# The addition to the row sums on VectorE instead of GpSimd, and each score product in four squares

## The chip, the cores and the metric

The kernel runs on one core of a Trainium2 chip. A core has five engines that each work through a queue of their own in order: TensorE (matrix products, PE in the rows, with its weight loads listed as PEld), VectorE (DVE), ScalarE (ACT), GpSimd (POOL) and SyncE (SP, which issues most transfers). They wait for each other on semaphores. The metric is the device time of one execution in microseconds (us); lower is better.

## What is computed

Three steps follow each other: attention that keeps only the 32 largest scores of each row, a dense layer pair with ELU, and a mixture of 8 experts of which each token takes one. Cut to what matters:

```python
# q, k, v: (4, 8, 576, 64)
scores = scale * np.matmul(q, k.transpose(0, 1, 3, 2))
kth = np.partition(scores, -32, axis=-1)[..., -32:-31]
scores = np.where(scores >= kth, scores, -1e9)
attn = np.exp(scores - scores.max(-1, keepdims=True))
attn = attn / (attn.sum(-1, keepdims=True) + 1e-09)
x = (attn @ v) laid out as (2304, 512)

h = x @ w_in                                  # (512, 2048)
x = np.where(h > 0, h, np.exp(np.minimum(h, 0)) - 1) @ w_out

# each token: gate by cosine similarity to 8 expert vectors, then the best expert alone
out[t] = gate[t] * (np.maximum(x[t] @ w1[e], 0) @ w2[e])
```

The change touches two places of the attention: the product that makes the scores, and the `+ 1e-09` on the row sums.

## The kernel before

The attention is cut into 144 tiles `T` of 128 query rows by 576 keys. A unit is one batch, one pair of heads and one block of the sequence (rows 0 to 255, or 256 to 575). A unit of the first block has 4 tiles in 2 groups (a group is the same 128 rows for both heads of the pair), one of the second block has 5 tiles in 3 groups; the third group holds the last 64 rows of both heads in one tile. There are 80 groups `G` in all. The tiles go through a software pipeline written out by hand: every engine runs the same loop over slots `s`, and in slot `s` each engine does one step of a tile that is a fixed number of slots old.

- TensorE in slot `s`: the reciprocals of a finished group turned (`turn_rec`, L674), scores of a coming group for keys 0 to 287 (`score(G, 0)`, L659), a piece of the dense layers (`mlp`, L714 and L723), the probabilities of tile `s-4` turned (`turn`, L667 and L668), scores for keys 288 to 575 (`score(G, 1)`), a second piece of the dense layers, and the product with `v` (`weigh`, L692) where a group ends.
- ScalarE: copies of the scores out of the accumulators (L964), `expo` of tile `s-3` (L979), which also makes the row sum `rowsum`, `drop` of tile `s-2` (L971), the casts `x_h` (L1004), copies of the turned probabilities (L988), and in the first slots casts of `w_in` (`win_h`, L1050).
- VectorE: the search for the 32nd largest value of each row (MAX8 and MATCH_REPLACE, L1227 and L1236, on `larger_of` and `smaller_of`), `larger` (L1223), `reciprocal` (L1269), and `normalise` (L1280 and the lines behind it), which writes `x_f`.
- GpSimd: `total` (L483), `both_halves` and `smaller` (L501, L508), `mask` (L543), `widen` (L490, L493), and after them `x_l` (L476) and in the first slots `win_l` (L514).

The row sums pass through these hands: ScalarE's `expo` writes `rowsum`; GpSimd's `total` adds 1e-9 at the head of its slot; VectorE's `reciprocal` waits for that; GpSimd's `widen` at the end of the slot waits for the reciprocal and spreads it over 128 columns; TensorE turns it in the next slot.

The scores: for a group, `score` issues one product for each head. The stationary operand is a 64 x 128 slice of `q_t` (head 0 in partitions 0 to 63, head 1 in 64 to 127), the moving operand 64 x 288 of `k_t`, and each head has an accumulator bank of its own, `sc[n % 2]`. The product is float32, and the trace shows each float32 product as two records of a weight load and a matrix product. What is called a score block below are the two products of one call of `score`, so 4 records. The third group of a unit uses another operand (`q_diag`, L651) and one product of full size.

`weigh` (L692) has products of another cut: 128 partitions deep and 64 columns of `vals` wide, one head to accumulator partitions 0 to 63 and the other to 64 to 127, in turn, ten in a row.

The dense layers of a batch are spread over the slots from slot 25 on; before that TensorE has the attention alone. Behind the last slot come the rest of the last batch's dense layers, the routing, and the expert loop.

Of the kernel before, what the change touches and what calls it, by code (L numbers as in the profile page):

```python
# [5 lines left out]
ALU = mybir.AluOpType  # L6
# [13 lines left out]
def attention_moe_program(nc, q, k, v, w_in, w_out, emb, tau, w1, w2, out):  # L20
# [43 lines left out]
    with ctx:  # L64
# [3 lines left out]
        def sem(name):  # L68
            return ctx.enter_context(nc.semaphore(name))
# [117 lines left out]
        mlp_free = [sem("mlp_free0"), sem("mlp_free1")]  # L187
        elu_neg, elu_exp = sem("elu_neg"), sem("elu_exp")
        logits_done, logits_out = sem("logits_done"), sem("logits_out")
        g_done, sum_done = sem("g_done"), sem("sum_done")  # L190
        row_ready, x2_out = sem("row_ready"), sem("x2_out")
        dve_step = sem("dve_step")
        emb_sq, emb_scaled, emb_tr, emb_ready = sem("emb_sq"), sem("emb_scaled"), sem("emb_tr"), sem("emb_ready")
# [275 lines left out]
        def _(pool):  # L469
# [6 lines left out]
                pool.tensor_tensor(x_l[blk][:, j * n:(j + 1) * n], x_f[:, 0:n], x_h[blk][:, j * n:(j + 1) * n].bitcast(F32),  # L476
                                   ALU.subtract).then_inc(xl_done, 1)

            def total(G):

                sums_ = rowsum[:, G % 2, 0:2 if whole(G) else 1]
                wait(pool, exp_done, last_of(G) + 1)
                pool.tensor_scalar(sums_, sums_, 1e-9, 1.0, ALU.add, ALU.mult).then_inc(sum_done, 1)  # L483

            def widen(G):

                wait(pool, rec_done, G + 1)
# [57 lines left out]
            both_halves(0)  # L545
            smaller(0)
            for s in range(END):
                if 0 <= s - 4 < NT and ends_group(s - 4):
                    total(group_of(s - 4))
                if s + 1 < NT:  # L550
                    both_halves(s + 1)
                    smaller(s + 1)
                if 0 <= s - 2 < NT:
                    mask(s - 2)
                if 0 <= s - 4 < NT and ends_group(s - 4):
                    widen(group_of(s - 4))
                if whole_in(s) is not None:
                    split_x(whole_in(s))
                for c, i in pieces_in(s):
                    split_w_in(c, i)  # L560
# [54 lines left out]
        def _(pe):  # L615
# [22 lines left out]
            def score(G, hf):  # L638

                u, g_ = place(G, GPU)  # L640
                b, blk, j = unit(u)
                T = first_of(G)
                if hf == 0:

                    wait(pe, prep_evac, ahead(u, PPU) + (3 if blk == 0 else 1 if g_ < 2 else 2))
                keys = slice(hf * HS, (hf + 1) * HS)
                if g_ == 2:
                    n = score_at(G, hf, 0)
                    wait(pe, sc_evac, n - 1)
                    wait(pe, larger_done, T)  # L650
                    pe.matmul(sc[n % 2][:, 0:HS], q_diag[:, :], k_t[:, j, keys],  # L651
                              start=True, stop=True).then_inc(sc_half, 1)
                    return
                for hh in range(2):
                    n = score_at(G, hf, hh)
                    of = slice(hh * D, (hh + 1) * D)
                    wait(pe, sc_evac, n - 1)
                    wait(pe, larger_done, T - 1 + hh if hf == 0 else 0)
                    pe.matmul(sc[n % 2][:, 0:HS], q_t[of, u % 2, g_ * P:(g_ + 1) * P], k_t[of, j, keys],  # L659
                              start=True, stop=True).then_inc(sc_half, 1)  # L660

            def turn(T):

# [515 lines left out]
        def _(dve):  # L1179
# [84 lines left out]
            def heads_in(G):  # L1264
                return slice(0, 2 if whole(G) else 1)

            def reciprocal(G):
                wait(dve, sum_done, G + 1)
                dve.reciprocal(rowrec[:, G % 2, heads_in(G)], rowsum[:, G % 2, heads_in(G)]).then_inc(rec_done, 1)  # L1269

            def normalise(G):
# [14 lines left out]
            def slot(s):  # L1286
# [9 lines left out]
                if s + 1 < NT and starts_group(s + 1):  # L1296
                    larger(s + 1)
                if summed is not None:
                    reciprocal(summed)
                if old is not None:  # L1300
                    chain.until(("without", old, 0, 1))
                    eight(old, 0, 2)
                if new is not None:
                    wait(dve, folded, new + 1)
                    without(new, 0, 0)
# [322 lines left out]
```

## Time and profile before

| what | value |
|---|---|
| time, median of 3 runs | 1219.2 us (1217.15 to 1220.05) |
| the profiled execution's own time | 1218.86 us |
| its span, first to last instruction | 1217.1 us |
| mean granted TensorE clock | 0.967 |
| TensorE busy | 1137.3 us (93%) |
| VectorE busy | 916.3 us (75%) |
| ScalarE busy | 732.7 us (60%) |
| GpSimd busy | 563.0 us (46%) |

Of the profiled execution 1.76 us lie outside its span. A busy share is the time in which at least one instruction of the engine ran. Rows of the timeline give start, duration, engine, line, operation, what is written and read, the number of instructions merged into the row, and in brackets how long the engine had been idle and what ended that. "Granted clock" is the share of TensorE's full 2.4 GHz: 0.5 is 1.2 GHz.

### The profile page before, as it was taken

How to read it: one execution, taken by the hardware profiler on the slowest of the kernel's cores; microseconds unless marked ns; L12 is line 12 of the kernel's file. 1: busy time of each engine (PE TensorE's matmuls, PEld its weight loads, DVE VectorE, ACT ScalarE, POOL GpSimd, SP SyncE). 2: the span in 40 equal slices, each digit the busy share in tenths (PEclk: the TensorE clock that was granted, in tenths of full speed). 3: DMA queues.
4: the chain of work that ended last, by engine and by line, in shares of the span. 5: the costliest groups of instructions: out<-in, count | busy, mean ns of one | idle time of the engine just before them, and what ended most of it. 6: DMA issues, size and time to landing. Idle time of an engine off the chain costs nothing. (4 is left out here: it accounts for less than half of the span.)

```text
span 1217.1 us, 23909 instructions
## 1 busy us (share of the span) xinstructions
PE 1137.3 (93%) x7271; PEld 901.5 (74%) x7271; DVE 916.3 (75%) x3405; ACT 732.7 (60%) x1720; POOL 563.0 (46%) x768
## 2 busy tenths in 40 slices
PE   4667799999999999999999999999999999999997
PEld 2444587787678788767877876788887788888886
DVE  4989999889998988998898899886148565436351
ACT  3666677577668667766766866775353354436341
POOL 3787856545655654666555566564000112121211
PEclk9766799999999999999999999999999999999999
DMA  6410011110001111000111100000052166235411
GB/s 220 119 41 12 6 25 26 25 42 7 12 16 38 25 26 45 9 8 15 38 25 34 39 7 7 22 8 2 18 208 85 52 235 235 100 144 187 163 35 40
DMA packets 80356, 73.00 MB, mean 60 GB/s; under 512 B 60454, under 2 KB 60454, under 8 KB 79728
## 3 DMA queue, kind: packets, MB, share of 16 engines
q1 hardware_dynamic: 74096, 56.13, 14.7%
q0 software_dynamic: 3520, 10.75, 2.6%
q10 hardware_dynamic: 2624, 4.72, 1.1%
q8 instruction: 54, 0.88, 0.3%
q14 instruction: 62, 0.51, 0.1%
HBM read 62.14 MB, written 10.22 MB: 59 GB/s over the span
## 5 line engine op out<-in xcount | busy, mean ns | idle before, releaser
L543 POOL TENSOR_TENSOR probs<-scores,probs 128x576 f32<-128x576 f32 x144 | 204.0, 1417 | 256.4 <-ACT probs L971 256.3
L723 PE MATMUL mlp<-g,wout 128*128 128x320 f32 (+1 forms) x1024 | 278.6, 414 | 1.5 <-issue 1.2
L1227 DVE MAX8 top<-larger_of 128x8 f32<-128x288 f32 x576 | 246.0, 448 | 1.4
L723 PEld LDWEIGHTS mlp<-g,wout 128*128 128x128 f32 x1024 | 186.4, 191 | 65.3 <-issue 24.7
L1236 DVE MATCH_REPLACE8 larger_of<-top,larger_of 128x288 f32<-128x288 f32 x432 | 189.2, 443 | 0.0
L714 PE MATMUL mlp<-x_h,win_h 128*128 128x256 f32 (+1 forms) x512 | 163.4, 319 | 10.4 <-ACT mlp L1038 5.2
L964 ACT COPY scores<-sc 128x288 f32<-128x288 f32 x288 | 103.3, 404 | 84.8 <-PE sc L659 69.6
L714 PE MATMUL mlp<-x_h,win_l 128*128 128x256 f32 (+1 forms) x512 | 151.8, 296 | 0.0
L714 PE MATMUL mlp<-x_l,win_h 128*128 128x256 f32 (+1 forms) x512 | 151.6, 296 | 0.0
L501 POOL TENSOR_TENSOR smaller_of<-scores 128x288 int32<-128x288 int32 x144 | 115.0, 799 | 38.0 <-ACT scores L964 18.3
L1227 DVE MAX8 top<-smaller_of 128x8 f32<-128x288 f32 x288 | 131.7, 457 | 0.0
L508 POOL TENSOR_TENSOR smaller_of<-smaller_of,larger_of 128x288 int32<-128x288 int32 x144 | 115.1, 799 | 17.4 <-DVE larger_of L1223 6.7
L692 PE MATMUL pv_ps<-probs_t,vals 128*64 128x128 f32 (+3 forms) x1600 | 105.5, 282 | 18.8 <-ACT probs_t L988 9.4
L714 PEld LDWEIGHTS mlp<-x_h,win_h 128*128 128x128 f32 x512 | 97.7, 191 | 32.6 <-issue 20.9
L659 PE MATMUL sc<-k_t,q_t 64*128 64x288 f32 x512 | 114.0, 503 | 7.5 <-DVE larger_of L1223 3.4
L692 PEld LDWEIGHTS pv_ps<-probs_t,vals 128*64 128x64 f32 (+1 forms) x1600 | 86.8, 146 | 43.3 <-issue 28.7
L979 ACT ACTIVATE probs<-probs,negmax 128x576 f32<-128x576 f32 x144 | 112.6, 782 | 1.8 <-POOL probs L543 1.6
L971 ACT ACTIVATE probs<-scores,thr 128x576 f32<-128x576 f32 x144 | 112.1, 778 | 0.1
L988 ACT COPY probs_t<-tp 128x640 f32<-128x640 f32 x144 | 98.5, 684 | 21.5 <-PE tp L668 20.4
L1343 DVE SCALAR_TENSOR_TENSOR g<-g,mlp 128x256 f32<-128x256 f32 (+1 forms) x128 | 57.4, 449 | 65.5 <-ACT g L1027 65.1
L667 PE MATMUL tp<-ident,probs 128*128 128x128 f32 x576 | 94.1, 289 | 8.7 <-ACT probs_t L988 8.7
L1125 ACT ACTIVATE h_rows<-sc 128x512 f32<-128x512 f32 x42 | 25.1, 597 | 125.9 <-PE sc L843 125.9
(232 smaller groups left out, 2180.9 us busy)
## 6 DMA issues: line engine op xcount, KB each, us to landing
w_exp<-in_moe_w SPq DMA_DIRECT2D x16, 2048.0 KB, 14.1
raw_q<-in_q SPq DMA_DIRECT2D x64, 64.0 KB, 2.0
raw_k<-in_k SPq DMA_DIRECT2D x32, 128.0 KB, 2.3
vals<-in_v SPq DMA_DIRECT2D x32, 128.0 KB, 2.4
g<-in_moe_w_in SPq DMA_DIRECT2D x4, 1024.0 KB, 5.2
wout<-in_moe_w_out SPq DMA_DIRECT2D x1, 4096.0 KB, 14.3
x_rows<-g ACTq DMA_DIRECT2D x12, 256.0 KB, 2.0
x_rows<-g ACTq DMA_DIRECT2D x8, 192.0 KB, 2.1
```

Source lines behind the costliest of these rows:

```text
L501: pool.tensor_tensor(smaller_of[:, T % 2, :].bitcast(I32), s_[:, 0:HS], s_[:, HS:S], ALU.add).then_inc(summed_up, 1)
L508: pool.tensor_tensor(m_, m_, larger_of[:, T % 4, :].bitcast(I32), ALU.subtract).then_inc(folded, 1)
L543: pool.tensor_tensor(pr, scores[:, T % NSC, :], pr, ALU.subtract).then_inc(mask_done, 1)
L659: pe.matmul(sc[n % 2][:, 0:HS], q_t[of, u % 2, g_ * P:(g_ + 1) * P], k_t[of, j, keys], start=True, stop=True).then_inc(sc_half, 1)
L692: mm = pe.matmul(pv_ps[of, 0:n], vals[rows_, j, c, of], probs_t[rows_, buf, at:at + n], start=(c == 0), stop=(c == NCH - 1))
L714: mm = pe.matmul(mlp_ps[bank_][:, 0:NB[blk]], wp[:, c, i * P:(i + 1) * P], xp[blk][:, c * NB[blk]:(c + 1) * NB[blk]], start=(k_ == 1), sto ...
L723: mm = pe.matmul(mlp_ps[bank_][:, 0:NB[blk]], wout[:, c, i * P:(i + 1) * P], g[:, c * NB[blk]:(c + 1) * NB[blk]], start=(c == 0), stop=(c ...
L964: act.copy(scores[:, T % NSC, hf * HS:(hf + 1) * HS], sc[n % 2][:, 0:HS]).then_inc(sc_evac, 1)
L971: act.activation(probs[:, T % 3, 0:S], scores[:, T % NSC, :], ACT.Relu, bias=thr[:, T % 2, 1:2], scale=-BIG).then_inc(dropped, 1)
L979: act.activation(probs[:, T % 3, 0:S], probs[:, T % 3, 0:S], ACT.Exp, bias=negmax[:, T % 3:T % 3 + 1], scale=SCALE, accum_out=rowsum[:, G ...
L1227: ins = dve.max(ranks(T, half, 8 * r, 8 * r + 8), folds(T, half))
L1236: chain.mark(dve.match_replace(out=w_, in_to_replace=ranks(T, half, 8 * r, 8 * r + 8), in_values=w_, imm_value=NEG), ("without", T, half, r))
```

## The change

It has two parts. `total` goes from GpSimd's queue to VectorE's: VectorE now waits for ScalarE's `expo` itself, does the addition where the reciprocal stood, then one MAX8, and then the reciprocal. And each score product is issued as two products with 64 columns of `q_t` each, so that a head's result comes as two squares of the accumulator's partitions (0 to 63 and 64 to 127), and a score block has four products; the semaphore is raised by the second of a head.

```diff
@@ gpsimd
-            def total(G):
-
-                sums_ = rowsum[:, G % 2, 0:2 if whole(G) else 1]
-                wait(pool, exp_done, last_of(G) + 1)
-                pool.tensor_scalar(sums_, sums_, 1e-9, 1.0, ALU.add, ALU.mult).then_inc(sum_done, 1)
...
             for s in range(END):
-                if 0 <= s - 4 < NT and ends_group(s - 4):
-                    total(group_of(s - 4))
                 if s + 1 < NT:
                     both_halves(s + 1)
                     smaller(s + 1)
@@ tensor, score
                     wait(pe, sc_evac, n - 1)
                     wait(pe, larger_done, T - 1 + hh if hf == 0 else 0)
-                    pe.matmul(sc[n % 2][:, 0:HS], q_t[of, u % 2, g_ * P:(g_ + 1) * P], k_t[of, j, keys],
-                              start=True, stop=True).then_inc(sc_half, 1)
+
+                    for at in range(0, P, D):
+                        mm = pe.matmul(sc[n % 2][at:at + D, 0:HS], q_t[of, u % 2, g_ * P + at:g_ * P + at + D],
+                                       k_t[of, j, keys], start=True, stop=True)
+                    mm.then_inc(sc_half, 1)
@@ vector
+            def total(G):
+                sums_ = rowsum[:, G % 2, heads_in(G)]
+                wait(dve, exp_done, last_of(G) + 1)
+                chain.mark(dve.tensor_scalar(sums_, sums_, 1e-9, 1.0, ALU.add, ALU.mult), ("total", G))
+
             def reciprocal(G):
-                wait(dve, sum_done, G + 1)
+                chain.until(("total", G))
                 dve.reciprocal(rowrec[:, G % 2, heads_in(G)], rowsum[:, G % 2, heads_in(G)]).then_inc(rec_done, 1)
@@ vector, slot
                 if summed is not None:
-                    reciprocal(summed)
+                    total(summed)
                 if old is not None:
                     chain.until(("without", old, 0, 1))
                     eight(old, 0, 2)
+                if summed is not None:
+                    reciprocal(summed)
```

On VectorE, a slot in which a group's sums are finished, before the dense layers have begun (`rowsum` and `rowrec` are the sums and their reciprocals). Before:

```order
L1227 MAX top<-larger_of 128x8 [waits larger_done]
L1236 MATCH_REPLACE larger_of<-top,larger_of 128x288 [waits dve_step]
L1223 TENSOR_TENSOR larger_of<-scores,sc 128x288 [waits sc_evac]
L1269 RECIPROCAL rowrec<-rowsum 128x2 [waits sum_done]
L1227 MAX top<-larger_of 128x8 [waits dve_step]
L1236 MATCH_REPLACE larger_of<-top,larger_of 128x288 [waits dve_step,folded]
```

After:

```order
L1222 MAX top<-larger_of 128x8 [waits larger_done]
L1231 MATCH_REPLACE larger_of<-top,larger_of 128x288 [waits dve_step]
L1218 TENSOR_TENSOR larger_of<-scores,sc 128x288 [waits sc_evac]
L1265 TENSOR_SCALAR rowsum<-rowsum 128x2 [waits exp_done]
L1222 MAX top<-larger_of 128x8 [waits dve_step]
L1269 RECIPROCAL rowrec<-rowsum 128x2 [waits dve_step]
L1231 MATCH_REPLACE larger_of<-top,larger_of 128x288 [waits dve_step,folded]
```

The wait for GpSimd (`sum_done`) is gone, the wait for ScalarE (`exp_done`) stands in its place on the addition, and the reciprocal comes one MAX8 later.

On GpSimd, the end of a unit in the same stage, from the low half of `x` to the next weight piece. Before:

```order
L476 TENSOR_TENSOR x_l<-x_f,x_h 128x256 [waits xh_done]
L514 TENSOR_TENSOR win_l<-g,win_h 128x256 [waits win_hs]
L483 TENSOR_SCALAR rowsum<-rowsum 128x2 [waits exp_done]
L501 TENSOR_TENSOR smaller_of<-scores 128x288 [waits ranked,sc_evac]
L508 TENSOR_TENSOR smaller_of<-smaller_of,larger_of 128x288 [waits larger_done,summed_up]
L543 TENSOR_TENSOR probs<-scores,probs 128x576 [waits dropped]
L490 COPY rec_b<-rowrec 128x128 [waits rec_turned,rec_done]
```

After:

```order
L476 TENSOR_TENSOR x_l<-x_f,x_h 128x256 [waits xh_done]
L508 TENSOR_TENSOR win_l<-g,win_h 128x256 [waits win_hs]
L495 TENSOR_TENSOR smaller_of<-scores 128x288 [waits ranked,sc_evac]
L502 TENSOR_TENSOR smaller_of<-smaller_of,larger_of 128x288 [waits larger_done,summed_up]
L537 TENSOR_TENSOR probs<-scores,probs 128x576 [waits dropped]
L484 COPY rec_b<-rowrec 128x128 [waits rec_turned,rec_done]
```

The addition stood behind `x_l` and `win_l`, which wait for ScalarE; now nothing stands between them and the next tile's work.

On TensorE, two score blocks in the stage where the dense layers (here L723, later L718) fill the queue. Before:

```order
L659 MATMUL sc<-k_t,q_t 128x288 [waits larger_done,sc_evac,prep_evac]
L659 MATMUL sc<-k_t,q_t 128x288 [waits larger_done,sc_evac]
L723 MATMUL mlp<-g,wout 128x256 x4
L667 MATMUL tp<-ident,probs 128x128 [waits pt_evac,exp_done]
L667 MATMUL tp<-ident,probs 128x128 x3
L668 MATMUL tp<-ident,probs 96x128
L659 MATMUL sc<-k_t,q_t 128x288 [waits sc_evac] x2
```

After:

```order
L653 MATMUL sc<-k_t,q_t 64x288 [waits larger_done,sc_evac,prep_evac]
L653 MATMUL sc<-k_t,q_t 64x288
L653 MATMUL sc<-k_t,q_t 64x288 [waits larger_done,sc_evac]
L653 MATMUL sc<-k_t,q_t 64x288
L718 MATMUL mlp<-g,wout 128x256 x4
L662 MATMUL tp<-ident,probs 128x128 [waits pt_evac,exp_done]
L662 MATMUL tp<-ident,probs 128x128 x3
L663 MATMUL tp<-ident,probs 96x128
L653 MATMUL sc<-k_t,q_t 64x288 [waits sc_evac]
L653 MATMUL sc<-k_t,q_t 64x288
L653 MATMUL sc<-k_t,q_t 64x288 [waits sc_evac]
L653 MATMUL sc<-k_t,q_t 64x288
```

Each head's one product of 128 result rows has become two of 64; the second needs no wait of its own, and the order of everything else stays.

## Rows read from the trace of the kernel before

**Rows 1.** Windows by stage: length, busy time and count by engine, granted clock, DMA share, GB/s.
```profile
0.00:37.00 37.00, 13.96 (x43) 6.91 (x44) 20.11 (x81) 15.07 (x33) 16.87 (x61) 1.00 0.75 229
37.00:153.00 116.00, 84.19 (x465) 55.88 (x466) 105.78 (x443) 74.83 (x188) 91.64 (x119) 0.69 0.11 31
153.00:868.00 715.00, 699.72 (x5098) 560.46 (x5098) 616.62 (x2517) 491.90 (x1209) 407.23 (x520) 1.00 0.09 22
868.00:1217.00 349.00, 339.42 (x1670) 278.27 (x1668) 173.85 (x366) 150.87 (x290) 47.24 (x68) 0.99 0.36 130
```

**Rows 2.** Longest wait of TensorE from 153 to 868 us: total, times, longest.
```profile
PE mlp L714 <- DVE g L1343: 5.1, 5, 1.4
```

**Rows 3.** Waits from 37 to 153 us, two of the list.
```profile
DVE rowrec L1269 <- POOL rowsum L483: 8.2, 8, 1.7
...
ACT x_h L1004 <- DVE x_f L1280: 3.0, 4, 1.1
```

**Rows 4.** Timeline around 107 us, where VectorE waits for `total`.
```profile
105.87 0.40 ACT L1004 CAST x_h<-x_f 128x256 fp32r<-128x256 f32 x1 [0.28 <-DVE x_f L1280]
...
107.20 0.46 DVE L1223 TENSOR_TENSOR larger_of<-scores,sc 128x288 f32<-128x288 f32 x1 [0.58 <-ACT scores L964]
...
108.66 0.19 POOL L483 TENSOR_SCALAR rowsum<-rowsum 128x2 f32<-128x2 f32 x1
...
108.88 0.17 DVE L1269 RECIPROCAL rowrec<-rowsum 128x2 f32<-128x2 f32 x1 [1.23 <-POOL rowsum L483]
...
110.55 1.40 POOL L543 TENSOR_TENSOR probs<-scores,probs 128x576 f32<-128x576 f32 x1
```

**Rows 5.** Timeline of ScalarE: the row sum that this addition takes is written.
```profile
104.55 0.20 ACT L979 ACTIVATION_READ_ACCUMULATOR probs<-probs,negmax 128x1 f32 x1
```

**Rows 6.** Timeline around 129 us: the last such wait before the dense layers.
```profile
129.49 0.19 POOL L483 TENSOR_SCALAR rowsum<-rowsum 128x2 f32<-128x2 f32 x1
129.72 0.17 DVE L1269 RECIPROCAL rowrec<-rowsum 128x2 f32<-128x2 f32 x1 [1.67 <-POOL rowsum L483]
```

**Rows 7.** Timeline of TensorE at 47 and at 144 us: two waits.
```profile
47.07 0.46 PE L674 MATMUL pv_ps<-ident,rec_b 128*128 128x128 f32 x1 [0.27 <-POOL rec_b L490]
...
144.12 0.72 PE L659 MATMUL sc<-k_t,q_t 64*128 64x288 f32 x2 [1.29 <-DVE larger_of L1223]
```

**Rows 8.** Timeline of VectorE: a small operation and the instruction behind it.
```profile
120.94 0.15 DVE L1243 TENSOR_SCALAR negmax<-top 128x1 f32<-128x1 f32 x1
121.00 0.09 DVE L1236 MATCH_VALUE_LOAD smaller_of<-top,smaller_of 128x8 f32 x1
```

**Rows 9.** Weight loads of a score block and of what follows, at full clock.
```profile
507.59 0.30 PEld L659 LDWEIGHTS sc<-k_t,q_t 64*128 64x128 f32 x4
508.28 0.30 PEld L723 LDWEIGHTS mlp<-g,wout 128*128 128x128 f32 x2 [0.39 <-issue]
```

**Rows 10.** Weight loads of two lines, 153 to 868 us: count, ns min/median/max.
```profile
L659 PEld LDWEIGHTS sc<-k_t,q_t x408: 182/184/187, 154.5 to 814.1; 64*128 64x128 f32 x136
...
L692 PEld LDWEIGHTS pv_ps<-probs_t,vals x1380: 132/137/139, 159.7 to 857.3; 128*64 128x64 f32 x158, 96*64 96x64 f32 x40
```

**Rows 11.** The first two loads of a score block, and of a `weigh` block.
```profile
507.59 0.19 PEld L659 LDWEIGHTS sc<-k_t,q_t 64*128 64x128 f32 x2
...
261.80 0.14 PEld L692 LDWEIGHTS pv_ps<-probs_t,vals 128*64 128x64 f32 x2 [0.19 <-issue]
```

**Rows 12.** A whole `weigh` block, and eight steady records of 256 columns (start, us, what).
```profile
261.80 1.07 PEld L692 LDWEIGHTS pv_ps<-probs_t,vals 128*64 128x64 f32 x20 [0.19 <-issue]
263.04 0.14 PEld L674 LDWEIGHTS pv_ps<-ident,rec_b 128*128 128x128 f32 x1 [0.17 <-issue]
...
828.87 1.73 PE mlp L723 x8
```

**Rows 13.** The same two loads from 0 to 153 us, where the clock is mostly half.
```profile
L659 PEld LDWEIGHTS sc<-k_t,q_t x104: 182/285/335, 14.8 to 145.6; 64*128 64x128 f32 x104
...
L692 PEld LDWEIGHTS pv_ps<-probs_t,vals x220: 132/227/232, 45.2 to 148.7; 128*64 128x64 f32 x88, 96*64 96x64 f32 x22
```

More of the change, by code:

```diff
@@ L189, in attention_moe_program @@
         logits_done, logits_out = sem("logits_done"), sem("logits_out")
-        g_done, sum_done = sem("g_done"), sem("sum_done")
+        g_done = sem("g_done")
         row_ready, x2_out = sem("row_ready"), sem("x2_out")
```

## The prediction

> **What bounds the kernel now.** I read the windows by stage first [rows 1]. From 153 to 868 us TensorE is busy 699.7 of 715 us at a granted clock of 1.00 (2.4 GHz), and it is the bound: its longest wait for another engine totals 5.1 us [rows 2]. VectorE is busy 616.6 us there and has room. From 868 us on TensorE is busy 339.4 of 349 us, with work that the change does not touch. From 37 to 153 us it is otherwise: TensorE is busy 84 of 116 us at a mean clock of 0.69, VectorE 105.8 of 116. The list of waits for that stage names VectorE's wait for GpSimd's addition, 8.2 us in 8 times [rows 3]. So the two parts of the change meet two stages: the addition matters before 153 us, the squares matter where TensorE is the bound. A microsecond won before the dense layers start shifts all that follows.
>
> **The addition.** Look at one of the eight waits [rows 4]. VectorE has ended `larger` at 107.66 and waits 1.23 us for GpSimd's addition, which starts at 108.66. The row sum that it adds to was complete at 104.75 [rows 5]: the addition was late only because it stood in GpSimd's queue behind `win_l`, and that behind ScalarE's casts. After the change VectorE waits for ScalarE alone, which was ready 2.9 us before, so this wait goes and no wait takes its place on that instruction. Cost on VectorE: one small operation. Such an operation lasts 0.15 us, but the next one starts 0.06 us after it [rows 8], so 0.06 us each for 80 groups, 4.8 us in all. Most groups lie where TensorE is the bound and cost nothing as long as VectorE keeps its 98 us of room there [rows 1]; about four lie where VectorE alone sets the pace (109 to 144 us), 0.25 us. The reciprocal now comes one MAX8 later, some 0.4 us; `widen`, which waits for it, is reached by GpSimd only behind the mask, which ran from 110.55 to 111.95 when the reciprocal had begun at 108.88 [rows 4], so this is covered; without the cover it would be 0.4 us for each group, 80 x 0.4 = 32 us. GpSimd loses 0.19 us of work per group.
>
> What is next late? Not all 8.2 us can be won, since VectorE is in a ring: its `x_f` lets ScalarE go on (`x_h`, `probs_t`, `scores`), and the scores let VectorE's `larger` go on, which waits 0.58 us just before the reciprocal [rows 4]. ScalarE in turn waits for TensorE's scores and TensorE for ScalarE's `probs_t`. That second ring runs nearly without slack once per two slots, and what it loses to VectorE is what ScalarE waits for `x_f`: 3.0 us in 4 times [rows 3]. That I take as the gain up to 127 us. To it come 0.27 us that TensorE waits for the spread reciprocals at 47 us [rows 7], since GpSimd gets there earlier by its 0.19 us and a gap. Then from 109 us to the first product of the dense layers at 149.2 VectorE is alone on the path, with one more wait of 1.67 us [rows 6]; of this 1.3 us can be used, because at 144.12 TensorE had waited 1.29 us for VectorE [rows 7] and then becomes the late one itself. And the score blocks on the ring at half clock get shorter: the load of 128 columns lasts up to 335 ns there, that of 64 columns up to 232 [rows 13], so 0.09 us for each of about six blocks, 0.5 us. Sum: 3.0 + 0.3 + 1.3 + 0.5 - 0.25 = 4.8 us. Bounds: nothing if the second ring turns out to set the pace by itself, 8.2 us if every wait goes without a successor. I take 4.0 us, near the sum and below it, because each removed wait can leave a small one behind that this trace cannot show.
>
> **The squares.** A score block takes 0.69 us from its first load to the next engine mode's first load [rows 9]. How much of that is streaming? Eight records of 256 columns take 1.73 us when nothing interrupts [rows 12], 0.216 each, so a record of 288 columns takes 0.243 us. The four records of a block would need 0.97 us one after another; they fit in 0.69 with a load and a tail, so the two heads, which use different partitions of the array, run at once. The first load is not hidden: nothing streams while it runs. It lasts 182 ns for 128 columns, while the loads of `weigh`, with 64 columns, last 132 ns [rows 10]: 0.050 us less. Against that stand two more products in the block. The start of a second, parallel one costs about 7 ns: the first two loads together cover 0.19 us where one lasts 0.182, and in `weigh` 0.14 where one lasts 0.132 [rows 10, 11]. Two more are 0.014 us. New block: 0.69 - 0.050 + 0.014 = 0.65 us, if all four stream at once. The 408 records from 153 us on [rows 10] are 102 blocks, and TensorE is the bound: 102 x 0.036 = 3.7 us.
>
> Do four stream at once? `weigh` shows it for two neighbours in columns over the same rows: 20 records of 128 columns (0.108 us each) would take 2.16 us in a row and the block took 1.24 [rows 12]. The score block shows it for two neighbours in rows. No row shows both together, but each accumulator partition and each operand partition then serves two streams, which each of the two cases has already shown. I therefore take it as the likely case.
>
> The Trainium skill, page "TensorE: Matmul & The Clock Gate", Part 3, speaks against this part: it says that a weight load overlaps running products only where the row group differs, and two squares of one head share theirs. The trace does not bear that out for columns: the second load of `weigh` starts within 10 ns of the first over the same 128 rows [rows 11]. By that rule the squares of a head would go one after the other, which is the first slower rival.
>
> **The sum.** Against the profiled execution's 1218.86 us (span 1217.1 and 1.76 around it): 1218.86 - 4.0 - 3.7 = 1211.2 us. The median of the runs shown is 0.3 us above that execution, which I neglect.
>
> **The rivals.**
> - The second ring (ScalarE and TensorE) already sets the pace before 149 us, and the waits of VectorE only move from the reciprocal to `larger`. For it: ScalarE's waits for `x_f` are short, 3.0 us against 8.2; against it: they are there. Only the squares gain: 1218.9 - 3.7 = 1215.2 us.
> - The squares' loads bring nothing, because the first load of a square is not shorter at 64 rows, and the two further starts remain: 102 x 0.014 = +1.4 us, so 1218.9 - 4.0 + 1.4 = 1216.3 us. With both of these together about 1219.
> - Every wait for the addition is won: 1218.9 - 8.2 - 3.7 = 1207.0 us.
> - Slower, first: the two squares of a head stream one after the other. Each block then holds two records more in a row, 0.49 us: 102 x (0.49 - 0.036) = 46, so 1218.9 - 4.0 + 46 = 1261 us.
> - Slower, second: the four first loads go one behind the other although the streams overlap. By the difference of the two loads [rows 10] 64 columns cost 0.050 us, so the last square starts 0.15 us after the first instead of 0.02, and the block takes 0.79 us: 0.10 more than now, 102 x 0.10 = 10, so 1218.9 - 4.0 + 10 = 1225 us. Any such mechanism turns the whole change into a loss from 7.7 / 102 = 0.075 us per block on.
>
> **How the numbers follow.** Chances: forecast 0.45; all waits won 0.04; ring binds 0.17; squares bring nothing 0.12; both 0.09; serial squares 0.07; serial loads 0.06. The forecast is the likeliest, 1211.2. The range goes from 1207.0 (all waits won) to 1217.5, which takes in the ring (1215.2) and the idle squares (1216.3) and leaves out 0.22. A change of 0.2% is 2.4 us, about what a measurement of this kernel can tell from none. Faster by more than that: 0.45 + 0.04 + 0.17 + two thirds of 0.12 = 0.74. Within it: 0.04 + 0.08 = 0.12. Slower: 0.07 + 0.06 + 0.01 = 0.14.
>
> **What would show it.** In the changed profile a score block's first load should last about 132 ns and the next mode's load should start 0.65 us after it, with the four products of a block overlapping; 1.14 us would mean serial squares, 0.79 serial loads. The wait of the reciprocal for GpSimd must be gone and no wait for ScalarE of more than some tenths stand on the addition; ScalarE's 3.0 us of waits for `x_f` should shrink, and the first product of the dense layers should start near 145 us instead of 149.2. If it starts near 149 while `larger` waits longer, the ring was the bound. From there to the last score block the time should be 3.7 us shorter. The forecast is wrong altogether if the half-clock stretches before 153 us move so that TensorE's part of the ring grows.

## The result and the profile after

| | before | after |
|---|---|---|
| time, median of 11 runs each | 1218.27 us (1217.15 to 1220.66) | 1215.03 us (1213.76 to 1216.97) |
| ratio after to before | | 0.9973, 95% interval 0.9964 to 0.9981 |
| the profiled execution | 1218.86 us | 1214.19 us |
| its first `mlp` product of the dense layers starts at | 149.20 us | 144.90 us |
| from there to the last `weigh` product | 708.20 us | 711.15 us |
| from there to the end | 359.71 us | 356.38 us |

The changed kernel is faster by 3.2 us. I had forecast 7.7. The time lies in the range and the sign is right, but the sum is not, and the table says where. The ratio here and below is that of the means. The start of the dense layers moved as forecast, to "near 145". The stretch behind it, which should have become 3.7 us shorter, became 2.95 us longer. And 3.3 us of the difference between the two profiles lie in the last stage, which the change does not touch.

Windows of the profile after, the stages of [rows 1] (the borders moved with the dense layers); columns as there:

```profile
0.00:37.00 37.00, 13.50 (x67) 5.78 (x68) 20.18 (x82) 15.24 (x33) 16.84 (x61) 1.00 0.75 229
37.00:149.00 112.00, 79.22 (x564) 50.32 (x564) 107.97 (x453) 74.39 (x188) 88.82 (x108) 0.74 0.12 32
149.00:860.00 711.00, 690.25 (x5448) 544.49 (x5445) 635.40 (x2585) 487.96 (x1200) 391.96 (x451) 1.00 0.09 22
860.00:1212.00 352.00, 341.95 (x1711) 282.04 (x1710) 175.08 (x368) 154.05 (x299) 47.13 (x68) 0.99 0.36 130
```

The borders of these windows and of [rows 1] cut off different work. From the first `mlp` product to the last `weigh` product exactly, first the profile before, then the one after:

```profile
149.20:857.40 708.20, 693.76 (x5054) 555.13 (x5055) 618.95 (x2529) 489.02 (x1202) 408.80 (x522) 1.00 0.09 21
```

```profile
144.90:856.05 711.15, 690.40 (x5461) 544.66 (x5463) 639.05 (x2601) 488.64 (x1202) 393.92 (x453) 1.00 0.09 22
```

TensorE works 3.4 us less and stands idle 20.8 us instead of 14.4. VectorE, third busy figure of each row, rose from 619.0 to 639.1 us, 20.1 us for some 70 additions that I had put at 0.06 us each.

**The squares, as forecast.** Weight loads of one score block and of what follows, timeline of the profile after, the counterpart of [rows 9]:

```profile
505.41 0.21 PEld L653 LDWEIGHTS sc<-k_t,q_t 64*64 64x64 f32 x8
506.06 1.38 PEld L718 LDWEIGHTS mlp<-g,wout 128*128 128x128 f32 x6 [0.44 <-issue]
```

Eight loads, those of the four squares of a block (two for each product of before), fit into 0.21 us, and the next mode's first load starts 0.65 us after the first of them; before, that was 0.69. One after another, eight records of 288 columns would take 1.94 us (0.243 each, by [rows 12]), so the four products overlap. The loads last 132 ns, as those of `weigh` do [rows 10]. The line of the scores from 149 us on (count, ns min/median/max, first and last start):

```profile
L653 PEld LDWEIGHTS sc<-k_t,q_t x808: 128/132/134, 153.1 to 812.2; 64*64 64x64 f32 x162
```

**The start of the dense layers, as forecast.** TensorE, timeline of the profile after; 149.20 before:

```profile
144.90 0.36 PE L709 MATMUL mlp<-x_h,win_h 128*128 128x256 f32 x1
```

**What was not in the sum.** The addition on VectorE in the profile after (count, ns min/median/max):

```profile
L1265 DVE TENSOR_SCALAR rowsum<-rowsum x80: 143/262/1106, 42.4 to 845.8; 128x2 f32<-128x2 f32 x64, 128x1 f32<-128x1 f32 x16
```

An addition on 128 x 2 numbers takes up to 1.1 us. Timeline around one of the longest, VectorE and GpSimd alone:

```profile
219.12 0.44 DVE L1231 MATCH_REPLACE8 larger_of<-top,larger_of 128x288 f32<-128x288 f32 x1
219.15 1.41 POOL L537 TENSOR_TENSOR probs<-scores,probs 128x576 f32<-128x576 f32 x1 [3.71 <-ACT probs L966]
219.48 1.10 DVE L1265 TENSOR_SCALAR rowsum<-rowsum 128x2 f32<-128x2 f32 x1
220.49 0.45 DVE L1222 MAX8 top<-larger_of 128x8 f32<-128x288 f32 x1
```

GpSimd's mask runs from 219.15 to 220.56, and the addition ends at 220.58, not before. Of the 64 additions of two columns 55 began while a GpSimd instruction ran, and 54 of these ended 23 to 30 ns after it, whatever its length. The nine others lasted 157 to 166 ns. Seven microseconds on, the addition of a third group, which has one column:

```profile
225.88 0.80 POOL L495 TENSOR_TENSOR smaller_of<-scores 128x288 int32<-128x288 int32 x1
226.03 0.15 DVE L1265 TENSOR_SCALAR rowsum<-rowsum 128x1 f32<-128x1 f32 x1
226.10 0.45 DVE L1222 MAX8 top<-larger_of 128x8 f32<-128x288 f32 x1
```

Here GpSimd runs just as much, from 225.88 to 226.68, and the addition is over in 0.15 us. All 16 of one column last 143 to 154 ns, also the nine that began while a GpSimd instruction ran. So two columns wait for GpSimd and one does not. MAX8 and MATCH_REPLACE8 on 288 columns are not held either: all of them last 431 to 465 ns.

The Trainium skill states a rule of this kind. Its page "SBUF — State Buffer", section "Who interferes with whom", says that a `tensor_scalar` of VectorE in a two-port mode shares a port pair with GpSimd, and that whoever issues first has the pair for the whole instruction while the other is blocked; the page "VectorE: DVE Perf Modes", section "What auto-detection actually checks", says that an instruction takes that mode if its single source and its destination are in SBUF and their outermost non-unit dimensions are both even or equal. The durations above agree for two columns; of a single column that section says nothing, and there the runs decide. I had not weighed it, because the operation was so small.

TensorE's waits from 140 to 860 us in the profile after, the counterpart of [rows 2] (total us, times, longest):

```profile
PE mlp L709 <- DVE g L1345: 8.8, 11, 1.7
...
PE sc L653 <- DVE larger_of L1218: 1.5, 4, 0.4
```

8.8 us in 11 times for VectorE's `g`, where it had been 5.1 in 5.

**The clock before and at the start of the dense layers.** The first 3.7 us behind the start, in the profile before and in the one after:

```profile
149.20:152.90 3.70, 3.70 (x19) 3.69 (x19) 3.69 (x16) 1.16 (x4) 2.43 (x3) 0.50 0.01 2
```

```profile
144.90:148.60 3.70, 3.70 (x34) 3.57 (x38) 3.70 (x16) 1.40 (x4) 2.82 (x3) 1.00 0.02 7
```

The stage before begins at half clock and the one after at full clock, and such stretches, 0 to 3.7 us long, lie there in some profiles of the experiments too. Nor was the way to the start the same: from 37 us to it the mean granted clock was 0.70 before and 0.73 after. Two more profiles of the changed kernel (below) reached the start at 144.05 us with 0.78 and at 145.95 us with 0.69. So at the clock of before the start may come 3.3 us earlier rather than 4.3. Among the other kernels the start does not follow the clock so plainly (144.06 at 0.69, 146.41 at 0.72).

**The last stage.** Windows of 3.4 us, first the profile before, then the one after; the figure behind the busy times is the granted clock:

```profile
920.90:924.30 3.40, 3.40 (x9) 2.03 (x8) 3.26 (x9) 0.00 (x0) 0.30 (x1) 0.50 0.28 77
958.50:961.90 3.40, 3.40 (x9) 2.64 (x8) 0.75 (x1) 0.00 (x0) 0.56 (x1) 0.50 0.27 77
```

```profile
920.90:924.30 3.40, 3.40 (x17) 2.54 (x17) 3.16 (x9) 0.42 (x1) 0.00 (x0) 1.00 0.19 69
958.50:961.90 3.40, 3.37 (x22) 2.71 (x20) 0.31 (x1) 1.14 (x3) 1.12 (x2) 1.00 0.20 77
```

Before has two stretches at half clock there, after none. The time from the last `weigh` product to the end is 356.3 to 356.6 us in the six profiles without such a stretch, 357.8 to 358.3 in the six with one, and 359.7 and 359.9 in the two with two, so a stretch costs some 1.7 us, and two are the difference of the last row of the table. So the profiles differ by 4.67 us = 4.3 (start) - 2.95 (the long stage) + 3.3 (these stretches), and the last term is not the change's. Below I therefore compare, beside the medians, the start of the dense layers and the stage from there to the last `weigh` product, which these late stretches do not reach. Its first 57 to 60 us still depend on the clock and on how early they begin, so the tables give its late part too: from the 17th product of `turn_rec` (206.82 us in the profile before, 204.68 in the one after) to the same end. Of the 2.95 us by which the stage became longer, 2.15 lie ahead of that product and 0.8 behind it.

### The profile page after: what moved, and what is told of

The parts are those of the page before. It is cut to its first block and busy times, and to the rows that moved or that the text cites. A ratio compares the mean times of both kernels' runs of the same rounds, so it can differ in the third digit from the quotient of the medians.

```text
span 1212.4 us, 24933 instructions
## 1 busy us (share of the span) xinstructions
PE 1124.9 (93%) x7783; PEld 882.6 (73%) x7783; DVE 938.6 (77%) x3485; ACT 731.6 (60%) x1720; POOL 544.7 (45%) x688
## 3 DMA queue, kind: packets, MB, share of 16 engines
q1 hardware_dynamic: 74096, 56.13, 14.8%
## 5 line engine op out<-in xcount | busy, mean ns | idle before, releaser
L718 PE MATMUL mlp<-g,wout 128*128 128x320 f32 (+1 forms) x1024 | 277.0, 412 | 1.9 <-issue 1.4
L718 PEld LDWEIGHTS mlp<-g,wout 128*128 128x128 f32 x1024 | 185.9, 191 | 67.4 <-issue 26.3
L502 POOL TENSOR_TENSOR smaller_of<-smaller_of,larger_of 128x288 int32<-128x288 int32 x144 | 114.8, 798 | 20.2 <-DVE larger_of L1218 10.5
L653 PE MATMUL sc<-k_t,q_t 64*64 64x288 f32 x1024 | 107.5, 468 | 7.3 <-DVE larger_of L1218 3.2
```

The lines of the kernel that those rows point to most:

```text
L502: pool.tensor_tensor(m_, m_, larger_of[:, T % 4, :].bitcast(I32), ALU.subtract).then_inc(folded, 1)
L653: mm = pe.matmul(sc[n % 2][at:at + D, 0:HS], q_t[of, u % 2, g_ * P + at:g_ * P + at + D], k_t[of, j, keys], start=True, stop=True)
L718: mm = pe.matmul(mlp_ps[bank_][:, 0:NB[blk]], wout[:, c, i * P:(i + 1) * P], g[:, c * NB[blk]:(c + 1) * NB[blk]], start=(c == 0), stop=(c ...
```

## The experiments

The kernels ran in three groups, each beside the kernel before on the same chip (1218.22, 1218.42 and 1218.22 us). "Stage" is always the time from the first `mlp` product to the start of the last `weigh` product in the profile, "late" its part from the 17th product of `turn_rec` on. The theory under test, called A in the expectations: a two-column addition on VectorE is held by the running GpSimd instruction, and the time that VectorE loses there reaches TensorE. The rivals stand in the expectations beside it: above all that the addition costs because it lies in VectorE's chain, whatever its form.

| kernel | median us (range, runs) | ratio, 95% | start | stage | late | VectorE busy |
|---|---|---|---|---|---|---|
| before | 1218.27 | | 149.20 | 708.20 | 650.58 | 916.3 |
| changed | 1215.03 (1213.76 to 1216.97, 11) | 0.9973, 0.9964 to 0.9981 | 144.90 | 711.15 | 651.38 | 938.6 |
| squares only | 1215.87 (1212.78 to 1217.78, 12) | 0.9979, 0.9969 to 0.9989 | 149.21 | 705.42 | 647.99 | 915.9 |
| addition only | 1220.05 (1216.31 to 1221.84, 12) | 1.0007, 0.9995 to 1.0018 | 144.90 | 713.39 | 653.58 | 939.4 |
| by column | 1212.56 (1209.94 to 1214.89, 6) | 0.9957, 0.9941 to 0.9973 | 145.27 | 706.81 | 649.14 | 923.8 |
| no addition | 1211.65 (1208.73 to 1212.14, 6) | 0.9942, 0.9929 to 0.9955 | 144.23 | 706.09 | 647.87 | 917.3 |
| changed, again | 1213.46 (1213.11 to 1214.95, 5) | 0.9963, 0.9951 to 0.9976 | 144.05 | 711.22 | 651.44 | 938.2 |
| unrelated, two columns | 1214.75 (1213.95 to 1215.54, 6) | 0.9969, 0.9957 to 0.998 | 146.41 | 710.75 | 651.53 | 941.1 |
| unrelated, by column | 1211.26 (1209.48 to 1213.96, 6) | 0.9943, 0.993 to 0.9956 | 144.30 | 707.58 | 649.15 | 924.4 |
| reciprocal at once | 1214.87 (1213.31 to 1215.92, 7) | 0.997, 0.996 to 0.9981 | 145.21 | 709.69 | 651.12 | 929.8 |
| changed, third | 1215.12 (1212.99 to 1216.31, 9) | 0.9972, 0.996 to 0.9983 | 145.95 | 710.59 | 651.49 | 938.8 |
| by column, again | 1211.31 (1209.62 to 1212.63, 6) | 0.994, 0.9924 to 0.9956 | 144.45 | 707.43 | 649.17 | 923.8 |
| addition only, by column | 1215.91 (1212.53 to 1217.31, 12) | 0.9975, 0.9964 to 0.9987 | 144.06 | 709.18 | 651.33 | 923.8 |
| two tensors | 1214.99 (1213.23 to 1215.78, 10) | 0.9971, 0.996 to 0.9983 | 144.01 | 711.16 | 651.41 | 940.8 |

The late part repeats within 0.1 us: 651.38, 651.44 and 651.49 for the three profiles of the changed kernel, 649.14 and 649.17 for the two by column. The whole stage repeats less well (711.15, 711.22 and 710.59; 706.81 and 707.43).

### Each part alone

Squares only: the kernel before with this in `score`.

```diff
-                    pe.matmul(sc[n % 2][:, 0:HS], q_t[of, u % 2, g_ * P:(g_ + 1) * P], k_t[of, j, keys],
-                              start=True, stop=True).then_inc(sc_half, 1)
+                    for at in range(0, P, D):
+                        mm = pe.matmul(sc[n % 2][at:at + D, 0:HS], q_t[of, u % 2, g_ * P + at:g_ * P + at + D],
+                                       k_t[of, j, keys], start=True, stop=True)
+                    mm.then_inc(sc_half, 1)
```

> The kernel before with the four squares alone; the addition stays with GpSimd. Theory A (port): the changed kernel's VectorE is late because its addition over two columns stands still until the GpSimd instruction that is running has ended; the squares are innocent and gain 0.040 us for each of 102 blocks, so about 1214 us against 1218.3. Theory B (pace): TensorE, with shorter score blocks, runs into VectorE whatever the addition costs, and the squares' gain is given back in waits for VectorE's g: about 1217 us, with TensorE's waits for g well above 5.1 us.

The start stays at 149.21, and the stage is 2.8 us shorter. The 102 blocks, each 0.040 us shorter, would give 4.1; the late part alone is 2.6 us shorter. Some of it comes back, as TensorE waits longer for `g` (squares only, waits from 140 to 860 us):

```profile
PE mlp L717 <- DVE g L1346: 7.0, 6, 1.5
```

It was 5.1 [rows 2]. The median gain is 2.4 us, between the 1214 us of theory A and the 1217 of theory B. That the squares help is settled, and two other pairs of the table, each with the same form of the addition, agree: 2.1 to 2.2 us in the late part. It is somewhat less than forecast.

Addition only: the changed kernel with the one product of before.

> The kernel before with the addition on VectorE alone, and scores in two products as before. Theory A: the dense layers start some 4 us earlier, but the held additions put VectorE late by 19 us of busy time in the TensorE-bound stage and give 3 to 6 us of it back: 1216 to 1219 us. Theory B: the addition by itself costs little in that stage, because the TensorE blocks are not shorter: about 1214.5 us.

The half that should bring 4.0 us brings nothing, ratio 1.0007. Its start is 144.90, so 4.3 us are won there, and the stage is 5.2 us longer, 3.0 of them in the late part. Both halves of the reading hold: the wait is gone, and something else costs more than it gave. The median, 1220.05, lies a little above what I had expected of theory A. The twelve runs fall into two groups, four at 1216.3 to 1216.7 us and eight at 1219.2 to 1221.8; the profile is one of the first four and has no half-clock stretch in the last stage. No profile shows one of the eight.

### The form of the addition

By column: the changed kernel, with the addition as two operations of one column.

```diff
-                sums_ = rowsum[:, G % 2, heads_in(G)]
-                chain.mark(dve.tensor_scalar(sums_, sums_, 1e-9, 1.0, ALU.add, ALU.mult), ("total", G))
+                for h in range(2 if whole(G) else 1):
+                    sum_ = rowsum[:, G % 2, h:h + 1]
+                    chain.mark(dve.tensor_scalar(sum_, sum_, 1e-9, 1.0, ALU.add, ALU.mult), ("total", G))
```

> The changed kernel with the addition done column by column: two additions of 128x1 in place of one of 128x2, same result. Theory A: an addition over one column is not held (in the changed kernel the sixteen of 128x1 lasted 143 to 151 ns, those of 128x2 up to 1106), so VectorE's busy time falls by some 15 us although it has 64 instructions more, the waits for g shrink, and the time is about 1210 us. Theory B: nothing changes or it gets slower by the extra instructions: 1215 us or a little more.

The addition's line, by column (count, ns min/median/max):

```profile
L1266 DVE TENSOR_SCALAR rowsum<-rowsum x144: 141/144/154, 42.5 to 841.9; 128x1 f32<-128x1 f32 x144
```

144 instructions instead of 80, and none over 154 ns. VectorE is busy 14.8 us less than in the changed kernel, and the stage is 4.3 us shorter. More instructions cost less, which excludes their number as the cause. The median, 1212.56, lies between theory A's 1210 and theory B's 1215, 2.5 us off either; the durations and the stage decide for A.

No addition: in place of `total` VectorE only waits for the row sums.

```diff
             def reciprocal(G):
-                chain.until(("total", G))
...
                 if summed is not None:
-                    total(summed)
+                    wait(dve, exp_done, last_of(summed) + 1)
```

> The changed kernel without the addition of 1e-9 on the row sums (this part of the computation is left out): the reciprocal stands where it stands in the changed kernel and VectorE waits for ScalarE's exp before the MAX8. Theory A: as by column, less two small operations of 0.06 us: 1209 to 1210 us. Theory B: 1214.5 to 1215 us.

This is the floor: start 144.23, stage 706.09, median 1211.65 us (above the 1209 to 1210 of theory A). By column lies 0.7 to 1.3 us above it in the stage and 1.3 in the late part, the changed kernel 5.1 and 3.5.

### The operation, or its place in the chain

Both of these leave the addition out and issue in its place an operation whose result nothing reads, for 77 of the 80 groups, once as 128x2 and once as two of 128x1.

```diff
+                if summed < 77:
+                    chain.mark(dve.tensor_scalar(dve_tick[:, 0:2], ident[:, 0:2], 1e-9, 1.0, ALU.add, ALU.mult))
```

The other has `for h in range(2 if summed < 77 else 0)` and `[:, h:h + 1]` in both operands.

> The kernel without the addition on the row sums (that part of the computation is left out), with an unrelated addition of 128x2 in its place that nobody needs (for the first 77 groups). Theory A (held by GpSimd's running instruction): it is held as the real one was, VectorE's busy time rises by some 20 us and the time is that of the changed kernel, 1214 to 1215 us. Theory C (the chain exp, addition, reciprocal, spread is what costs): nobody waits for this addition, so it costs its 0.06 us: 1212 us.

> The same with two unrelated additions of 128x1 in place of the one of 128x2. Theory A: not held, about 1212.5 us, as the kernel by column. Theory C: as the run before, 1212 us. If the time is that of the 128x2 one under theory A (1214.5), it is the number of operations that costs and not the form.

The line of the unrelated operation, first with two columns, then by column:

```profile
L1300 DVE TENSOR_SCALAR dve_tick<-ident x77: 158/495/1102, 42.3 to 828.4; 128x2 f32<-128x2 f32 x77
```

```profile
L1300 DVE TENSOR_SCALAR dve_tick<-ident x154: 139/144/151, 42.4 to 822.9; 128x1 f32<-128x1 f32 x154
```

The operation that computes nothing of use costs what the real one cost (stage 710.75 against 711.15), and by column it costs what the real one does by column (707.58 against 706.81 and 707.43). The medians, 1214.75 and 1211.26 us, lie where theory A had them within 1.3 us; theory C had 1212 for both, which fails for the first. The chain from the sum to the reciprocal has no part in it; that rival fell. The changed kernel beside these two:

> The changed kernel itself, on the same chip as the three that follow. Both theories: 1215 us, as measured before (1213.8 to 1217.0).

Start 144.05 and stage 711.22: the stage repeats that of the first profile within 0.1 us, the start less well. The median, 1213.46 us, is lower than the 1215 expected.

### Is VectorE's spare time free?

The forecast rested on "as long as VectorE keeps its 98 us of room". This kernel is by column, but the reciprocal stands directly behind the additions, so that it waits for them to end instead of starting behind a MAX8 that covers it:

```diff
                 if summed is not None:
                     total(summed)
+                    reciprocal(summed)
                 if old is not None:
                     chain.until(("without", old, 0, 1))
                     eight(old, 0, 2)
-                if summed is not None:
-                    reciprocal(summed)
```

> The kernel by column with the reciprocal directly behind the additions, ahead of the MAX8. It waits for the additions' results, some 0.1 us per group on VectorE: 80 x 0.1 = 8 us of busy or waiting time. If VectorE's room in the TensorE-bound stage is real, 1212.6 us as by column; if it is as tight as theory A says, about 1 us slower, 1213.5.

Around 218.6 us of it (VectorE):

```profile
218.58 0.20 DVE L1266 TENSOR_SCALAR rowsum<-rowsum 128x1 f32<-128x1 f32 x2
218.82 0.17 DVE L1270 RECIPROCAL rowrec<-rowsum 128x2 f32<-128x2 f32 x1
218.90 0.44 DVE L1222 MAX8 top<-larger_of 128x8 f32<-128x288 f32 x1
```

Nothing here is long, and each group still costs VectorE some 0.08 us more (6.0 us of busy time in 80 groups), and the stage rises by 2.3 to 2.9 us against the two runs by column, the late part by 2.0. The median, 1214.87 us, is above both expectations. The room is not free. The same from the other pairs: the changed kernel has VectorE 14.8 us busier than by column and a stage 3.7 to 4.3 us longer; by column it is 6.5 us busier than with no addition and 0.7 to 1.3 us longer. Between a tenth and a half of what VectorE does more arrives in the stage, although it is idle over 70 us of it and TensorE is the bound. The ways differ. Between squares only and the changed kernel TensorE's waits for VectorE's `g` and `larger_of` in the stage grow from 7.3 to 10.5 us, 3.2 of the 5.7 us that lie between them; where the rest arises is not traced. Here the waits for `g` did not grow. A wait for ScalarE's copies of the scores appeared instead, which the list by column does not have (waits from 140 to 860 us):

```profile
PE sc L653 <- ACT scores L959: 1.8, 3, 0.6
```

### Is the lead of the columns real, and what else is held?

The lead of "by column" had come from two separate groups of runs, and was near their spread. So it was measured beside the changed kernel.

> The changed kernel again, beside the next three on one chip, since their differences are near what two separate series can tell. Theory A (a 128x2 TENSOR_SCALAR of VectorE is held by the GpSimd instruction that runs): 1213.5 to 1215 us, as in the two series before, and at least 2 us slower than the kernel with the addition by column. If the latter's lead (1212.6 against 1215.0) was chance, both come out within 1 us of each other.

> Squares, and the addition on VectorE as two operations of one column. Theory A: 1211.5 to 1213 us, additions of 141 to 154 ns, the stretch from the first mlp product to the last vals product near 706.8 us. If the lead was chance: within 1 us of the changed kernel beside it.

1215.12 against 1211.31 us; the two intervals of the ratio do not meet (0.996 to 0.9983, and 0.9924 to 0.9956). It is real: 3.8 us here, 3.5 for the unrelated operations, which ran beside each other, and 0.9 and 2.5 between kernels of separate groups (1213.46 and 1215.03 against 1212.56).

Addition only, by column: the addition by column, with the one product of before.

> The addition on VectorE by column, but each score product in one piece as before: the forecast's first part without the hold. Theory A: dense layers start near 145 instead of 149.2 us (-4.2), and the stretch from there grows by about 1.4 us as the columns cost beside the squares (706.81 against 705.42): 1218.3 - 4.2 + 1.4 = 1215.5 us, ratio 0.998. Rival (any addition on VectorE costs what it cost in two columns, 5.2 us in that stretch): 1219.5 us, as the addition alone had (1220.05).

1215.9 us, as theory A had it to 0.4 us. The first half of the forecast, without the hold, brings a ratio of 0.9975: start 144.06, stage 709.18, 1.0 us longer than before instead of 5.2 (late part 0.75 instead of 3.0).

Two tensors: the addition in one instruction of another form.

```diff
-                chain.mark(dve.tensor_scalar(sums_, sums_, 1e-9, 1.0, ALU.add, ALU.mult), ("total", G))
+                chain.mark(dve.tensor_tensor(sums_, sums_, eps[:, heads_in(G)], ALU.add), ("total", G))
```

`eps` is a tile that is filled with 1e-9 once, ahead of the loop.

> As the changed kernel, but the addition is one TENSOR_TENSOR of 128x2 with a tile that holds 1e-9 in both columns. Theory A in its narrow form (only a one-source operation of an even number of columns is held): each lasts about 150 ns, 80 of them, and the kernel is at least as fast as by column, 1211.5 to 1213 us. The Trainium skill, page SBUF - State Buffer, section Who interferes with whom, says that a VectorE instruction with two SBUF inputs contends with a GpSimd instruction that reads SBUF; by that it is held as before, with durations up to 1.1 us, and the kernel comes to 1213.5 to 1215 us.

It is held again, and now with one column too: of these 16, six last 216 to 666 ns and end 14 to 18 ns behind the GpSimd instruction. The line (count, ns min/median/max), and the timeline around a one-column addition:

```profile
L1266 DVE TENSOR_TENSOR rowsum<-rowsum,eps x80: 149/398/1094, 42.5 to 844.9; 128x2 f32<-128x2 f32 x64, 128x1 f32<-128x1 f32 x16
```

```profile
224.97 0.79 POOL L496 TENSOR_TENSOR smaller_of<-scores 128x288 int32<-128x288 int32 x1
225.12 0.66 DVE L1266 TENSOR_TENSOR rowsum<-rowsum,eps 128x1 f32<-128x1 f32 x1
225.69 0.45 DVE L1223 MAX8 top<-larger_of 128x8 f32<-128x288 f32 x1
```

The same place had taken 0.15 us as a one-source operation of one column. So my narrow form of theory A fell: it is not the even number of columns as such, since a second source does the same. The page "SBUF — State Buffer" of the Trainium skill says, in the same section, that two inputs in SBUF contend with a GpSimd instruction that reads SBUF; this row agrees. The kernel's time is that of the changed one.

## Why the prediction was wrong, step by step

**Right.** VectorE's wait for GpSimd went, and the addition waits for nothing before 149 us: the dense layers start at 144.9, forecast "near 145" (three profiles of the same kernel give 144.05 to 145.95). My 4.0 us there measured 4.3, of which about 1 us may be the clock's. How the 4.0 were made up is borne out in part only: from 37 to 145 us ScalarE's waits for `x_f` shrank from 3.0 to 1.7 us and did not vanish, and `larger` waits for ScalarE 2.6 us instead of 1.7. The reciprocal behind one more MAX8 was covered: no wait of `widen` for it is left in the profile after. The four products of a block stream at once, and a block takes 0.65 us, as worked out from [rows 9 to 12]; no load waits for another. Both slower rivals for the squares fell, and so did the idle squares. The rival "second ring" gives 1215.2 us, nearly the measured time, but by luck: by it the start would have stayed at 149. (Its sum together with the idle squares is 1218.9 + 1.4 = 1220.3 us, not "about 1219".)

**Wrong: the price of the addition.** The step reads: "Such an operation lasts 0.15 us, but the next one starts 0.06 us after it [rows 8], so 0.06 us each for 80 groups, 4.8 us in all. Most groups lie where TensorE is the bound and cost nothing as long as VectorE keeps its 98 us of room there". Both halves failed.
- The size. [rows 8] shows a TENSOR_SCALAR of 128x1; the added one is 128x2. The 64 of two columns lasted 0.48 us on average, and VectorE became 22.3 us busier, not 4.8. I took the nearest row for the same row, and only one figure in its shape differed.
- The cover. I read 98 us of idle time in 715 as room. But TensorE's longest wait was already one for VectorE's `g`, five times [rows 2]: VectorE was the next to be late. With the long additions and the squares those waits became 8.8 us in 11 times. The squares, which speed TensorE up, leave it less slack against VectorE: in the late part the addition in two columns costs 3.0 us without them and 3.4 with them, by column 0.75 and 1.2.
- The sum of it: with the squares in both kernels, the stage is 711.15 us against 705.42 with the addition on GpSimd, 5.7 us for a term that stood at nothing. Of these, by column removes 3.7 to 4.3 (706.81 and 707.43): that was the hold. Another 0.7 to 1.3 are the small operations themselves, down to the 706.09 of no addition. The last 0.7 are there without any addition and lie in the first 60 us of the stage, which begins earlier; what makes them is not traced.

**Somewhat too large: the squares.** The block shrank by 0.040 us, forecast 0.036, but the stage by 2.8 instead of 3.7 us, and a part of what the blocks gave stands in TensorE's waits for `g`, 1.9 us more (some of it at the start of the stage, where the two profiles differ in clock). It is the same missed question: what is late next.

**The sum again, with the measured terms:** 1218.86 - 4.3 - 2.8 + 5.7 = 1217.5 us, against the profiled 1214.19; the 3.3 us between them are the two half-clock stretches of the last stage, which only the profile of before has. That this closes is no proof, since all the terms are differences of these same profiles. Against the median of before, which mixes runs with such stretches and without, it would be 1216.9; measured were 1215.03, 1213.46 and 1215.12. So about 2 to 3.5 us of the medians are not accounted for by the three terms. What decides how many of these stretches a run has, and whether the change makes them rarer, no run here settles. Nor is it settled why the start of the dense layers moves between 144.01 and 146.41 us among the kernels with the addition moved or left out; the clock on the way to it explains it for the three profiles of the changed kernel at most.

## What to carry to other kernels

Before a small operation goes to VectorE while GpSimd is busy, look for a row of the very form, sources and columns, because the size of the operands says little: one with a single source and a single column lasted 0.15 us, the same one with two columns up to 1.1. If no row shows the form, take the length of the GpSimd instruction beside it as the upper bound. And idle time of an engine is room only if no engine waits for it: where the longest wait of the bounding engine named VectorE, everything added to VectorE had a price in this kernel. The best of these kernels has the squares and the addition by column, 1211.3 and 1212.6 us against 1218.3, and computes the same.

## What the hardware showed that I had not expected

- A VectorE TENSOR_SCALAR on 128x2 numbers waits to the end of the running GpSimd instruction: 54 of the 55 that met one ended 23 to 30 ns behind it, the longest lasted 1106 ns; on 128x1 it does not wait (141 to 154 ns). With two sources even 128x1 is held, 0.66 us instead of 0.15; MAX8, MATCH_REPLACE8 and the reciprocal (137 to 166 ns in the kernel with two tensors, 128x2 among them) are not.
- Four float32 products of 64x64 squares run at once in one block, their eight loads in 0.21 us.
- In the last stage, where TensorE is busy 97% of the time, single stretches of 3.4 us at half clock appear in some executions and not in others (two in the profile before, none in the one after), each worth 1.7 us. In the 3.4 us ahead of the two, TensorE's work was partly products of 4 and 8 columns (from 917.4 us) or it stood idle for 0.9 us (955.1 to 958.5), but the profile after has such places too and no stretch. This is about the size of what many edits of this kernel bring, so a difference of two profiles has to be read stage by stage.
